# How many periods of the recurrence stand beside each mixing: 8, 6.75 and 5.5 become 10, 9 and 7.5

**Profiler page.** The page is one execution under the profiler, slowest core; times in us unless marked ns, Lnnn a source line. Parts: engine busy times, 40 slices in busy tenths (PEclk is TensorE's granted clock), DMA queues, the critical chain, the costliest instruction groups (busy, mean ns, idle before and its releaser), DMA issues. The chain is left out here.

```text
span 1096.9 us, 43471 instructions
## 1 busy us (share of the span) xinstructions
PE 975.4 (89%) x19008; PEld 706.6 (64%) x19008; DVE 580.8 (53%) x1405; ACT 362.4 (33%) x1114; POOL 263.9 (24%) x452
## 2 busy tenths in 40 slices
PE   3766776999999898899999888899999898999987
PEld 2665765666666776666666676666666677555566
DVE  5676664444335896344445987444335775110274
ACT  1332332322122455422122545422113454310165
POOL 3444433222222432122222432112222320000000
PEclk9999887999999899999999999999999898999989
DMA  8132323123211231111111221101110111000000
GB/s 228 47 93 73 84 81 99 33 61 100 77 34 52 61 82 42 55 34 42 54 49 40 72 72 51 51 25 40 48 40 19 41 47 36 21 1 1 0 14 25
DMA packets 64319, 58.22 MB, mean 53 GB/s; under 512 B 34676, under 2 KB 55668, under 8 KB 64132
## 3 DMA queue, kind: packets, MB, share of 16 engines
q1 hardware_dynamic: 64132, 55.45, 18.2%
HBM read 45.97 MB, written 7.86 MB: 49 GB/s over the span
## 5 line engine op out<-in xcount | busy, mean ns | idle before, releaser
L567 POOL TENSOR_TENSOR QI<-QT,masks 128x256 f32<-128x256 f32 x144 | 110.9, 770 | 363.6 <-DVE QT L748 363.4
L748 DVE STREAM_TRANSPOSE QT<-PB 128x256 f32<-128x256 f32 x192 | 83.8, 439 | 77.6 <-PE PB L1060 35.5
L1242 PE MATMUL PB<-uf,W 128*128 128x384 f32 x320 | 113.3, 500 | 0.7 <-issue 0.7
L632 ACT COPY TM<-PB 128x384 f32<-128x384 f32 x96 | 45.9, 478 | 199.5 <-DVE EW L883 110.6
L1274 PE MATMUL PB<-work,W 128*128 128x384 f32 x320 | 109.5, 494 | 0.0
L1019 PE MATMUL PB<-TM,QI 64*64 64x96 f32 x2304 | 87.0, 267 | 18.7 <-POOL QI L567 5.8
L1019 PEld LDWEIGHTS PB<-TM,QI 64*64 64x64 f32 x2304 | 60.1, 143 | 46.5 <-issue 32.0
L1242 PEld LDWEIGHTS PB<-uf,W 128*128 128x128 f32 x320 | 58.5, 191 | 47.1 <-issue 13.5
L584 POOL TENSOR_TENSOR BK<-EA,INV 128x160 f32<-128x160 f32 x96 | 49.9, 541 | 140.7 <-DVE INV L765 140.7
L1274 PEld LDWEIGHTS PB<-work,W 128*128 128x128 f32 x320 | 58.9, 190 | 37.4
L948 DVE TENSOR_SCALAR work<-PB 128x384 f32<-128x384 f32 x40 | 22.3, 557 | 108.1 <-PE PB L1249 54.2
(11 more groups left out here) (148 smaller groups left out, 1998.4 us busy)
## 6 DMA issues: line engine op xcount, KB each, us to landing
LA<-la_dram SPq DMA_DIRECT2D x96, 120.0 KB
EA<-ea_dram SPq DMA_DIRECT2D x45, 242.0 KB
EA<-ea_dram SPq DMA_DIRECT2D x90, 80.0 KB
VT<-vt_dram SPq DMA_DIRECT2D x48, 80.0 KB, 2.2
x_mid_dram<-XO SPq DMA_DIRECT2D x192, 20.0 KB, 1.9
xs<-x_mid_dram SPq DMA_DIRECT2D x24, 160.0 KB, 2.7
out_dram<-work SPq DMA_DIRECT2D x24, 160.0 KB, 2.2
W<-w_dram SPq DMA_DIRECT2D x7, 320.0 KB, 3.6
```

The costliest lines, as they stand in the source:

```text
L567: nc.gpsimd.tensor_tensor(gt(QI[j][:]), gt(QT[j][:]), (eye if j == 1 else twice).unsqueeze(1).to_broadcast([P, 4, C]), ALU.add).then_inc(q ...
L748: freed(nc.vector.transpose(ug(QT[j]), pair(ps, 0, TM)[:, :, :, 0:C]), group, i)
L1242: mm = nc.tensor.matmul(b_[:, j, 0:HW], W1[:, f, lo:lo + P], uf[:, f, j * HW:(j + 1) * HW], start=(f == 0 and m % 2 == 0), stop=(f == 1 an ...
```

**Old kernel.**

| what | value |
|---|---|
| time, median of 3 runs | 1095.07 us (1093.44 to 1097.17) |
| profiled execution: its own time, its span | 1098.72 us, 1096.9 us |
| busy: PE, DVE, ACT, POOL | 975.4 (89%), 580.8 (53%), 362.4 (33%), 263.9 (24%) us |
| mean granted TensorE clock | 0.952 of full speed |
| second mixing, 470 to 590 us: PE busy, granted clock | 120.00 of 120 us, 1.00 |
| third mixing, 730 to 830 us: PE busy, granted clock | 100.00 of 100 us, 1.00 |
| first attention: 353 to 405.6 us, 405.6 to 447 us: PE busy | 47.85 of 52.6 us, 32.78 of 41.4 us |
| last attention, no recurrence, 1040 to 1096.9 us: PE busy | 45.26 of 56.9 us |

**Computes.**

```python
for t in range(S):                       # S = 768; state is 40 x 40 for each of 4 x 8 heads
    y[:, :, t] = np.einsum('bhd,bhde->bhe', rt, state)
    Sa = np.einsum('bhde,bhe->bhd', state, at)
    state = state * wt[:, :, None, :] - np.einsum('bhd,bhe->bhde', Sa, bt) + np.einsum('bhd,bhe->bhde', vt, kt)
# mixing, x is (4, 768, 320)
u = x + (xt @ U @ V).transpose(0, 2, 1)
x = u + np.maximum(u @ w_ch1, 0.0) @ w_ch2          # 320 -> 1280 -> 320
# attention of expert e (4 experts, 64 wide), the two best of 4 gates weigh the results
a = softmax(causal(scale * (x @ wq[e]) @ (x @ wk[e]).T))
out += gate_e * (a @ (x @ wv[e]) @ wo[e])
```

**Modification.** One constant. Two periods more (2.25 in the second stretch) stand beside each mixing; an attention then has the groups of about three periods left instead of five, and with four places in a unit they are dealt out in its first seven units. No instruction's work changes.

```diff
-BESIDE_MIXING = (32, 27, 22)
+BESIDE_MIXING = (40, 36, 30)
```

**Estimate beforehand.** TensorE was taken to bound every stretch the change touches. From 1095.1 us, +47 in the mixings, -46 in the attentions and +5 of waits gave 1101 us, lowered to 1099 for possibly quicker bare units; range 1087 to 1110 us.

**Effect.** Run time went up by 1.1%.

| | before | after |
|---|---|---|
| time, median | 1094.26 us (1091.89 to 1097.17, 4 runs) | 1106.14 us (1105.56 to 1106.77, 4 runs) |
| ratio, 95% interval | | 1.0106 (1.0072 to 1.0140) |
| profiled execution: its own time, its span | 1098.72, 1096.9 us | 1106.19, 1104.3 us |
| places in the mixings without a mixing step | 4 of 32, 1 of 27, 0 of 22 | 10 of 40, 9 of 36, 3 of 30 |

The kernel got slower, by 11.9 us between the medians.

What follows compares the result with a forecast made beforehand.

Steps and rivals of the forecast that it cites:

- TensorE bounds the stretches: In every stretch the change touches, TensorE sets the time; no idle in the second and third mixing, 13 to 20% in an attention.
- only the price of a period in either place counts: Mixings and attentions: the work is unchanged, so only a period's cost in each place matters, making the move nearly even.
- The mixings gain 47 us: Three mixings: moving 2, 2.25 and 2 periods in, at 7.6 us each, adds 15 + 17 + 15 = 47 us.
- 5 us of waits: Mixings: with 10, 9 and 7.5 periods, TensorE waits about 2, 3 and 0 us more.
- The sum of 52: Mixings: the 47 us for moved periods together with the 5 us of extra TensorE waits.
- What tips it is density: Mixings: more periods beside each make TensorE wait about 2, 3 and 0 us more, tipping a nearly even move to slower.
- The attentions lose 46 us: Three attentions: taking groups out of their units makes them about 16 + 16 + 14 = 46 us shorter.
- a bare wide unit takes about 6 us: Attention units 7 to 10 without recurrence: the next score waits for both exponentials, about 6 us a unit, some 23.5 us.
- 16 + 16 + 14: The us saved in the three attentions, in order, about 46 us together.
- The sum of 1101: Whole kernel: 1095.1 + 47 - 46 + 5 = 1101 us, before allowing for quicker bare units.
- The way to the other side: Attentions: bare units near 5 us save 3 us more each; fewer mixing waits; near 1088 us. Faster by over 0.3%: chance 0.29.

**Why the prediction came out as it did.**

The prediction said slower, 1099 us with a range of 1087 to 1110; measured were 1106.14 us against 1094.26, a ratio of 1.0106 (1.0072 to 1.0140). The direction and the range held; the likeliest time was 7 us too low.

**The main cause.** The mixing is handed out in whole steps over a fixed number of places in the recurrence's periods. With two more periods beside each mixing there are more places than steps: 10 of 40, 9 of 36 and 3 of 30 places stayed empty, where it had been 4, 1 and 0. At an empty place a group of the recurrence comes before ACT, DVE or POOL has worked up the sums of the group two before it, and TensorE, which bounds these stretches, waits. Its idle time in the three stretches grew from 3.6, 2.9 and 3.8 us to 7.9, 10.1 and 3.8 us. That is 11.6 us, and the medians differ by 11.9 us. (In the two traces the moved work gives 5.5 us back besides, 46.0 us in the attentions against 40.5 us of busy time in the mixings; the kernels with filled places show no such gain.) With half a mixing step put at 19 of the 22 empty places, and the periods where the change puts them, the kernel took 0.9971 of the time of before instead of 1.0106. With the periods where they were and 36 more empty places it took 1.0377.

**TensorE bounds the stretches, and only the price of a period in either place counts.** The first half is right: TensorE was busy for 161.8 of 169.7 us in the first mixing of the changed kernel. The second half holds only where every place has a mixing step. With the empty places filled, the old and the new placing of the periods gave 0.9968 and 0.9971 of the time of before, equal within about 4 us; without that the gaps decided.

**The mixings gain 47 us, at 7.6 us a period, plus 5 us of waits.** The sum of 52 was what the trace showed (52.1 us), but by luck: its two terms were mis-sized in opposite ways. The price was right: 40.5 us of busy time for 48 more groups is 7.6 us for a period's nine. The number was not: 6.25 periods would be 56 groups, but some of them had stood behind an attention's last score, in the same stretches, so that 47 us became 40.5. The waits grew by 11.6 us, not by 5.

**What tips it is density, 2, 3 and 0 us of waits.** This is the step that failed: the waits grew by 4.4, 7.2 and 0.0 us, and for another reason. More periods beside a mixing do not make TensorE wait: with ten beside the first mixing and no empty place, it idled 0.0 us in 158.8. What counts is whether a mixing step stands between two groups. The kernel's text told that ahead of the run: the second mixing's weight over its places falls from 3,220 to 2,415 where one step weighs 3,400. The second mixing went from one empty place to nine and had the largest growth of idle time, 7.2 us, where 3 were forecast.

**The attentions lose 46 us; a bare wide unit takes about 6 us because the next score waits for both exponentials.** The size was right: 46.0 us, and units 7 to 10 took 23.4, 23.9 and 23.1 us where 23.5 was forecast. There is luck in it, since the 6 us were an estimate with no row behind them, and the reason holds only in part. In the second attention TensorE idled 6.2 of the 23.9 us: 1.5 us before scores that the exponential released, and the larger part for ACT's copies out of PSUM. The split was off too: 13.7 + 13.7 + 18.7 for 16 + 16 + 14.

**The sum of 1101 was then lowered to 1099, since bare units might be quicker.** They were not. The two traces differ by 7.4 us, near the 6 us of the sum, which is luck as well: the medians differ by 11.9 us (7.9 to 15.3 by the interval), since the profiled execution of before was 4.5 us above its median. Much of that may lie in its first mixing, which took 152.2 us at a granted clock of 0.98; with the same code and the same 3.6 us of idle time it took 149.0 us at 1.00 in the trace of the kernel in which only the third stretch was changed.

**The way to the other side** was bare units of 5 us each and fewer waits, with 1088 us; neither came.

The Trainium skill advises, in Perfetto Trace Analysis, section Matmul Optimizations, that matmuls run back to back in batches, as the engine's power follows its use. One trace agrees in direction: with pairs of mixing steps at every second place the second stretch idled 14.2 us and had a granted clock of 0.94, against 2.9 us and 0.99 before. The changed kernel's, with 10.1 us, stayed at 0.99. The first trace adds that pairing the large steps is no gain where the small groups between them depend on each other: the kernel lost 29.4 us to waits.

**What to carry to other kernels.**

Where a chain of small dependent groups is interleaved with large independent work, count the places and the pieces: once there are fewer pieces than places, the groups meet and the bounding engine waits, here 0.8 us for each of 36 new empty places and 0.7 us for each of 17. Cut the pieces smaller before you add places; in this kernel TensorE ran half of a step's matmuls early and the whole step was signalled at its end. When busy work only moves between two stretches that the same engine bounds, expect little from the move itself (here nothing beyond 4 us either way), and look for what it does to the gaps.

**What the runs showed of the hardware.**

The same matmuls of the first mixing, with the same 3.6 us of gaps, had 148.6 us of TensorE busy time at a granted clock of 0.98 in one trace and 145.4 us at 1.00 in another. So a difference of 3 us in a single pair of traces says nothing of a change.

Whether gaps bring the clock down is left open. In the first mixing it was 0.98 in both traces with ten empty places and 1.00 in both with the gaps filled. With 36 more empty places than before, the three stretches had 471.97 us of busy time against 460.47, at granted clocks of 0.96, 0.94 and 0.99 against 0.98, 0.99 and 0.99, but that is one trace. In the second mixing of the changed kernel the clock was 1.00 from 460 us on in spite of 6.9 us of gaps. Filling them made this part 4.6 us shorter (166.04 us, all of it busy), so a gap there did not cost more than its own length:

```profile
446.70:612.74 166.04, 166.04 (x3349) 111.92 (x3347) 81.79 (x194) 45.88 (x140) 47.02 (x78) 1.00 0.18 51
```
